# Experts 1 to 7 served in order of their token counts, in slots of fixed falling widths, instead of one width for all

## What was changed

Before slot 1 of the experts can be ordered, VectorE takes the eight counts, ranks experts 1 to 7 by them and writes, for each slot, the expert and the first row of each tile into a small table (`plan_order`). Slot number 2 then serves the expert with the most tokens in 448 columns, the next one in 432, and so on in steps of 16 down to 352. The sync engine reads the table for the addresses of weights and rows and issues the loads of rows, which ScalarE issued before. The table rows behind the counts are no longer blanked for all experts early in the kernel (eight transfers); a blank row block is scattered behind each expert's last row once counts are known, expert 0's with the last tile of tokens and the other seven behind the first slot's work of GpSimd. Whatever does not fit a slot's width goes to the loop of extra slots, whose plan (`plan_more`) allows for the new widths.

```diff
@@ -37,12 +37,12 @@
     CT = -(-CH // P)
     CHUNKS = -(-N // CH)
     NA = 2 * P
-    MORE = N // (CH + 1) + 1
+    STEP = 16
+    RANKS = E - 1
+    MORE = E + 1
     TAB = E + MORE
-    SLOTS = [(0, 0, NA), (0, NA, CH - NA)] + [(k, 0, CH) for k in range(1, E)]
+    SLOTS = [(0, 0, NA), (0, NA, CH - NA)] + [(k + 1, 0, CH - STEP * k) for k in range(RANKS)]
     LAST = len(SLOTS) - 1
...
-
-            k, at, _ = SLOTS[s]
+            done = 16 * sum(tiles(i) for i in range(min(s, LAST + 1) if isinstance(s, int) else LAST + 1))
+            return done if isinstance(s, int) else s * 64 - (64 * E - done)
+
+        def load_rows(eng, s, ready):
+
+            src = [routed[bass.ds(eng.value_load(first_row[0:1, s, t:t + 1], min_val=0, max_val=E * REG), P), :]
+                   for t in range(tiles(s))]
+            ready()
             for t in range(tiles(s)):
-                row0 = k * REG + at + column(s, t)
-                eng.dma_start(x_tiles(s)[:, t, :], routed[row0:row0 + P, :]).then_inc(rows_in, 16)
+                eng.dma_start(x_tiles(s)[:, t, :], src[t]).then_inc(rows_in, 16)
 
         def x_place(s, c):
...
@@ -564,10 +575,11 @@
 
             def load_slot(j, pieces=range(EPC)):
 
-                if isinstance(j, int):
-                    expert = slice(j, j + 1)
+                if isinstance(j, int) and j == 0:
+                    expert = slice(0, 1)
                 else:
-                    expert = bass.ds(sp.value_load(slot_of[0:1, bass.ds(j, 1)], min_val=0, max_val=E - 1), 1)
+                    at = first_of[0:1, j + 1:j + 2] if isinstance(j, int) else slot_of[0:1, bass.ds(j, 1)]
+                    expert = bass.ds(sp.value_load(at, min_val=0, max_val=E - 1), 1)
                 for i in pieces:
...
@@ -591,17 +603,33 @@
             early = NT - TPG
             for q in range(2):
                 sp.wait_ge(scattered[q], 16 * (1 + (early + 1 - q) // 2))
-            load_static(sp, 0)
+            sp.wait_ge(plan_early, 1)
+            load_rows(sp, 0, lambda: None)
             load_slot(0)
+
+            def all_scattered():
+                sp.wait_ge(first_pad, 16)
+                for q in range(2):
+                    sp.wait_ge(scattered[q], 16 * (NT // 2 + 1))
+
+            sp.wait_ge(plan_slots, 1)
             load_slot(1, range(RING))
-            for q in range(2):
-                sp.wait_ge(scattered[q], 16 * (NT // 2 + 1))
-            load_static(sp, 1)
-            load_slot(1, range(RING, EPC))
-            for j in range(2, E):
-                load_slot(j)
+            load_rows(sp, 1, all_scattered)
+            for k in range(1, E):
+                s = k + 1
+
+                def rows_free():
+                    sp.wait_ge(toks_kept, s)
+                    sp.wait_ge(x_turned, s * KC)
+                    if k == 1:
+                        sp.wait_ge(pads_out, 16 * (E - 1))
+
+                if k > 1:
+                    load_slot(k, range(RING))
+                load_rows(sp, s, rows_free)
+                load_slot(k, range(RING, EPC))
             last = last_slot(sp)
-            sp.wait_ge(stored, E * 64)
+            sp.wait_ge(stored, transfers(LAST + 1))
             run_more(sp, load_slot, last, True)
             sp.sem_inc(ended, 1)
...
@@ -684,14 +714,10 @@
                     if G == 0:
                         for kind, j in pieces_at(POOL_LO_AT, f):
                             make_lo(kind, j)
-                    if G == 0 and 0 <= f - BLANK_AT < E:
-                        blank_rows(f - BLANK_AT)
                 if not ahead:
-                    plan_constants()
+                    blank_pad()
                 norms(G, 0)
                 norms(G, 1)
-                if G == 0:
-                    pool.wait_ge(blank, 16 * E)
                 if not ahead:
...
@@ -701,7 +727,9 @@
                     hidden_step(G + 1, 0)
                     scatter(G, half, 2)
                 else:
-                    hidden_lo(0, lambda f: scatter(G, half, 2) if f == 1 else None)
+                    hidden_lo(0, lambda f: last_scatter(G, half) if f == 1 else None)
+                    for e in range(1, E):
+                        pad(e, pads_out)
 
...
-                pool.wait_ge(consts, 18)
-                g.memset(tile_at[:, CT - 1:CT], float(CH - P)).then_inc(consts, 1)
-
-            def blank_rows(e):
-
-                rows = routed[e * REG:e * REG + CH, :].rearrange("(p r) n -> p r n", r=4)
-                pool.dma_start(rows, row[0:BLANK, 0, :].unsqueeze(1).to_broadcast([BLANK, 4, ROW])).then_inc(blank, 16)
+                g.memset(slot_e[:, 0:1], 0.0).then_inc(consts, 1)
+
+            def blank_pad():
+
+                pool.wait_ge(hlo_ready, NG * FC + 2)
+                g.memset(pad_rows[:, 0:DM], 0.0).then_inc(pad_row, 1)
+                g.memset(pad_rows[:, DM:ROW].bitcast(I32), NO_TOKEN).then_inc(pad_row, 1)
+
+            def last_scatter(G, half):
+
+                pool.wait_ge(pad_row, 2)
+                pool.wait_ge(pads_ready, 1)
+                pool.sem_inc(begun, 1)
+                pad(0, first_pad)
+                scatter(G, half, 2)
 
             def tokens_of(s):
...
                     output_rows(0, 0)
             for c in range(KC):
                 rows_hi(1, c)
-            act.wait_ge(toks_kept, 2)
-            load_static(act, 2)
             output_rows(0, 1)
             for s in range(1, LAST):
...
                 keep_output(s, 1)
                 output_rows(s, 0)
                 rows_hi(s + 1, 2)
-                if s + 2 <= LAST:
-                    act.wait_ge(toks_kept, s + 2)
-                    load_static(act, s + 2)
                 keep_output(s, 2)
                 output_rows(s, 1)
             hidden_out_of_psum(LAST, lambda f: output_rows(LAST - 1, KC - 1) if f == 1 else None)
...
+            def plan_first():
+
+                dve.wait_ge(consts, 22)
+                plan_link(ve.tensor_copy(early_count[:, :], filled[0:1, 0:1]))
+                ve.tensor_scalar(redo, early_count[:, :], float(NA), None, ALU.is_lt)
+                plan_link(ve.tensor_scalar(first_f[:, 0:1], early_count[:, :], float(NA), None, ALU.is_ge))
+                plan_link(ve.tensor_scalar(first_f, tile_at[:, 0:2], float(-E * REG), first_f[:, 0:1], ALU.add, ALU.mult))
+                ve.tensor_scalar(first_row[:, 0, 0:2], first_f, float(E * REG), None, ALU.add).then_inc(plan_early, 1)
+                plan_link(ve.tensor_scalar(key, wide, float(-P), None, ALU.add))
+                ve.tensor_tensor(cols[:, 1:LAST, :], key.unsqueeze(2).to_broadcast([1, RANKS, CT]),
+                                 tile_at.unsqueeze(1).to_broadcast([1, RANKS, CT]), ALU.min)
+                plan_link(ve.tensor_scalar(cols[:, 0, :], tile_at, float(NA), float(CH - P), ALU.add, ALU.min))
+
+            def plan_order():
+
+                plan_link(ve.tensor_tensor(count[:, 0:E], filled[0:1, :], reg0, ALU.subtract))
+                ve.tensor_copy(slot_n[:, 0:1], count[:, 0:1])
+                plan_link(ve.scalar_tensor_tensor(out=key, in0=count[:, 1:E], scalar=float(E), in1=ids[:, 1:E],
+                                                  op0=ALU.mult, op1=ALU.subtract))
+                square = lambda a: a.unsqueeze(1).to_broadcast([1, RANKS, RANKS])
+                plan_link(ve.tensor_tensor(larger[:, :, :], square(key), key.unsqueeze(2).to_broadcast([1, RANKS, RANKS]), ALU.is_gt))
+                plan_link(ve.tensor_reduce(rank_e, larger[:, :, :], AX_X, ALU.add))
+                plan_link(ve.tensor_tensor(ranked[:, :, :], square(rank_e), ids[:, 0:RANKS].unsqueeze(2).to_broadcast([1, RANKS, RANKS]),
+                                           ALU.is_equal))
+                plan_link(ve.tensor_tensor(rank_m[:, :, :], ranked[:, :, :], square(ids[:, 1:E]), ALU.mult))
+                ve.tensor_reduce(slot_e[:, 1:LAST], rank_m[:, :, :], AX_X, ALU.add)
+                plan_link(ve.tensor_tensor(larger[:, :, :], ranked[:, :, :], square(count[:, 1:E]), ALU.mult))
+                plan_link(ve.tensor_reduce(slot_n[:, 1:LAST], larger[:, :, :], AX_X, ALU.add))
+                to_tiles = lambda a: a.unsqueeze(2).to_broadcast([1, LAST, CT])
+                ve.tensor_tensor(here_s[:, :, :], to_tiles(slot_n), cols[:, :, :], ALU.is_gt)
+                plan_link(ve.scalar_tensor_tensor(out=rows_s[:, :, :], in0=to_tiles(slot_e), scalar=float(REG), in1=cols[:, :, :],
+                                                  op0=ALU.mult, op1=ALU.add))
+                ve.tensor_copy(first_of[:, 1:LAST + 1], slot_e)
+                plan_link(ve.scalar_tensor_tensor(out=rows_s[:, :, :], in0=rows_s[:, :, :], scalar=float(-E * REG), in1=here_s[:, :, :],
+                                                  op0=ALU.add, op1=ALU.mult))
+                ve.tensor_scalar(first_row[:, 1:LAST + 1, :], rows_s[:, :, :], float(E * REG), None, ALU.add).then_inc(plan_slots, 1)
+
...
                 else:
                     put(b, G, half, 2)
+
```

(117 more changed lines are left out.)

24 lines of the change are left out of this document (7 added, 17 removed).

## What the kernel has to compute

```python
def _moe2_ref(x, expert_emb, tau, w1, w2):      # x (3072, 384), w1 (8, 384, 1024), w2 (8, 1024, 384)
    ...
    logits = xn @ en.T / tau
    expert_idx = np.argmax(logits, axis=1)
    ...
    gate_w = probs[np.arange(N), expert_idx]
    out = np.zeros((N, D), dtype=np.float32)
    for e in range(E):
        mask = expert_idx == e
        if not mask.any():
            continue
        h = np.maximum(x[mask] @ w1[e], 0.0)
        out[mask] = gate_w[mask, None] * (h @ w2[e])
    return out
```

## The kernel as it stood

| | before |
|---|---|
| time, median of 3 runs | 836.72 us (835.65 to 838.83) |
| the profiled execution: time / span | 842.1 us / 840.2 us |
| TensorE matmul busy | 812.3 us (97%) |
| TensorE weight load busy | 773.9 us (92%) |
| VectorE busy | 430.1 us (51%) |
| ScalarE busy | 282.4 us (34%) |
| GpSimd busy | 377.8 us (45%) |
| mean DMA rate | 103 GB/s |
| mean granted clock of TensorE | 0.988 |

### One profiled run, no edit

The page is one execution under the profiler, slowest core; times in us unless marked ns, Lnnn a source line. Parts: engine busy times, 40 slices in busy tenths (PEclk is TensorE's granted clock), DMA queues, the critical chain, the costliest instruction groups (busy, mean ns, idle before and its releaser), DMA issues. The chain is left out here.

```text
span 840.2 us, 17824 instructions
## 1 busy us (share of the span) xinstructions
PE 812.3 (97%) x7379; PEld 773.9 (92%) x7379; DVE 430.1 (51%) x1079; ACT 282.4 (34%) x583; POOL 377.8 (45%) x397
## 2 busy tenths in 40 slices
PE   6899899999999999999999999999999999999996
PEld 5788799999999999999999999998999999999995
DVE  6666355355445545536546444168486446356110
ACT  2334232232223223223223223353453353353340
POOL 3597336427417516615615533315362453452453
PEclk8999899999999999999999999999999999999999
DMA  9979302302212212212211201244556346334001
GB/s 280 280 205 308 97 29 79 98 20 87 85 34 87 60 50 78 78 50 78 79 41 54 69 1 52 72 145 142 156 160 188 105 120 203 109 124 134 25 3 57
DMA packets 79474, 86.56 MB, mean 103 GB/s; under 512 B 5640, under 2 KB 75984, under 8 KB 79392
## 3 DMA queue, kind: packets, MB, share of 16 engines
q1 hardware_dynamic: 67712, 62.88, 25.3%
q0 software_dynamic: 4960, 15.17, 5.4%
q10 hardware_dynamic: 6720, 7.36, 3.0%
HBM read 70.22 MB, written 15.95 MB: 103 GB/s over the span
## 5 line engine op out<-in xcount | busy, mean ns | idle before, releaser
L1521 PE MATMUL ps<-x_groups,weights 128*128 128x384 f32 x1728 | 318.5, 340 | 2.3 <-POOL weights L677 2.3
L1521 PEld LDWEIGHTS ps<-x_groups,weights 128*128 128x128 f32 x1728 | 299.5, 189 | 4.7 <-issue 2.8
L708 POOL TENSOR_TENSOR hT<-gate,hT 128x384 fp32r<-128x384 f32 x96 | 105.5, 1102 | 130.7 <-ACT hT L854 125.1
L1542 PE MATMUL ps<-weights,hT 128*128 128x392 f32 x864 | 160.8, 344 | 0.0
L1542 PEld LDWEIGHTS ps<-weights,hT 128*128 128x128 f32 x864 | 152.5, 188 | 0.4
L762 POOL TENSOR_TENSOR hT<-first_room,hT 128x448 fp32r<-128x448 f32 (+2 forms) x72 | 81.2, 1131 | 128.0 <-ACT hT L932 127.9
L1587 PE MATMUL ps<-x_groups,weights 128*128 128x448 f32 (+2 forms) x648 | 123.3, 348 | 0.0
L1234 DVE TENSOR_TENSOR gate<-ps,gate 128x384 f32<-128x384 f32 x96 | 53.5, 557 | 133.4 <-PE ps L1521 126.9
L1587 PEld LDWEIGHTS ps<-x_groups,weights 128*128 128x128 f32 x648 | 110.8, 189 | 7.3 <-ACT x_groups L922 0.2
L1610 PE MATMUL ps<-hT,weights 128*128 128x448 f32 (+2 forms) x576 | 110.7, 347 | 1.5 <-POOL hT L762 1.4
L1610 PEld LDWEIGHTS ps<-hT,weights 128*128 128x128 f32 x576 | 97.1, 189 | 8.2 <-POOL hT L762 2.3
(11 more groups left out here) (210 smaller groups left out, 925.1 us busy)
## 6 DMA issues: line engine op xcount, KB each, us to landing
staged<-in_moe_w SPq DMA_DIRECT2D x32, 384.0 KB, 3.7
h_f<-in_moe_w SPq DMA_DIRECT2D x16, 384.0 KB, 3.7
A_room<-in_moe_w SPq DMA_DIRECT2D x16, 384.0 KB, 3.7
routed<-row POOLq DMA_DIRECT2D x8, 673.8 KB, 10.4
weights_room<-routed ACTq DMA_DIRECT2D x28, 192.5 KB, 2.9
rk_raw<-in_rt SPq DMA_DIRECT2D x21, 256.0 KB, 3.6
rk_raw<-in_kt SPq DMA_DIRECT2D x21, 256.0 KB, 4.0
v_in<-in_v SPq DMA_DIRECT2D x22, 192.0 KB, 2.4
```

Source lines behind the costliest of these rows:

```text
L708: g.tensor_tensor(hT_lo[:, f, :], gate[:, f % 2, :], hT_hi[:, f, :].bitcast(F32), ALU.subtract).then_inc(hlo_ready, 1)
L1521: ins = te.matmul(ps[:, bank[f % 2], 0:GT], wt[:, c, fs], x[:, half, c, :], start=(c == 0 and m == 0), stop=(c == KC - 1 and m == 2))
L1542: ins = te.matmul(ps[:, BX2[i], 0:XW], h[:, f, ts], wt[:, f, :], start=(f == 0 and m == 0), stop=(f == FC - 1 and m == 2))
```

## Timing with the edit

Run time went down by 1.4%.

The changed kernel takes 825.82 us (median of 4 runs, 824.3 to 827.75), the kernel before 837.37 us (median of 4, 835.65 to 838.83): a ratio of 0.9862, with a 95% interval of 0.9839 to 0.9886, so 11.6 us less.

The account below looks back on a forecast made before the run. The prediction took TensorE to bound the expert stage, busy 30.00 of 30 us. From 836.7 us it took 25 us for work left out and added 7 us of waiting: 819 us, range 808 to 831 us.

Parts of the forecast that it names:

- The main cause of the gain: Expert stage on TensorE: widths 448 down to 352 drop 336 columns over seven experts; with related savings, 25 us less.
- the last output loop: Last expert slot on TensorE: three tiles instead of four save a quarter of its 17.1 us, 4.3 us.
- the hidden products: Expert matmuls on TensorE: 72 x 336 columns at 0.45 ns a column, 10.8 us less.
- the output products of the first six slots: Expert matmuls on TensorE: 72 x 240 columns at 0.45 ns a column, 7.7 us less.
- the transposes: Expert stage on TensorE: fewer tiles to transpose in three slots, about 2 us less by estimate.
- the price of knowing the order late: Ahead of slot 1: second expert's weights wait for ranking and VectorE's splits; some 10 us delay, 7 us TensorE wait.
- the blank rows left out early touch nothing on TensorE's path: Early kernel: leaving out the early writes of blank rows was claimed not to affect TensorE's path; no time counted.
- The way to the other side: Extra-slot loop: a count above its rank's width runs nine rounds, some 55 us each, about 1,310 us; slower had 0.13.

## Looking back

### Why the prediction was right, and where its parts were off

Forecast were 819 us, with a range of 808 to 831 us, and faster; measured were 825.8 against 837.4 us. The direction and the range held: the narrower slots gave 25.7 us, almost as forecast, the blank rows no longer written early some 4 us more, and waits and a fallen clock around slot 1 took about 18 us back, where 7 were forecast. The 6.8 us between forecast and result are the difference of two larger errors.

**The main cause of the gain was forecast rightly.** The prediction took 336 columns off TensorE at a pace of 0.45 ns a column, read from matmuls of 448 and 256 columns before, with a quarter of the last output loop and some transposes, 25 us in all. With all seven slots set back to 448 columns and everything else of the change kept, the kernel took 851.5 us: the widths are worth 25.7 us, more than the whole gain of 11.6 us. The terms hold one by one: TensorE's busy time in that run, less that in the changed kernel, is 11.1 us for the hidden products (forecast 10.8), 7.8 us for the output products of the first six slots (7.7), 4.4 us for the last output loop (4.3) and 1.6 us for the transposes (2, an estimate without a row behind it). TensorE was busy in 30.00 of 30 us in the middle of the expert stage before and after, so the time that was left out there came off the end.

**The step that failed most: the price of knowing the order late.** The prediction saw that the second expert's weights could no longer be fetched ahead, and counted 7 us of waiting ahead of slot 1. The results sum to about 18 us: 837.4 - 25.7 for the widths - 4.3 for the blank rows that are no longer written early (see below) would be 807.4 us, and the kernel took 825.8. In the traces the stretch from the experts' first hidden product to slot 2 went from 40.1 to 57.5 us. The prediction priced VectorE's work (the ranking and six splits) and overlooked the sync engine, whose waits and orders came one behind another. The change had put the row loads of slot 2 between the first four and the last four weight pieces of the second expert. These row loads wait until slot 1's rows are turned (586.6 us) and until the seven blank blocks behind the other experts have landed (588.2 us); pieces five and six stood behind them, were ordered at 591.7 us, and VectorE, which had to split both before it made slot 1's low halves (the second part of the split operand), was idle for 10.5 us. With only the order of these two loads exchanged the kernel took 816.6 us, 9.3 us less, and TensorE's wait for the low halves went from 10.9 to 2.4 us. Its waits ahead of slot 1 were then 6.2 us in all, near the 7 that were counted, but 3.8 of them were for slot 1's rows, which the prediction had not priced.

**The second part of that price.** Once TensorE had stood idle, its granted clock fell to 0.50, and slot 1's hidden products, 72 matmuls of 192 columns, took 12.1 instead of 8.7 us. This term was missing. With the order mended, slot 1's rows still came 3.8 us late. Three loads then fell into the same 15 us: the second expert's weights, of which four pieces had been ordered by 564 us before, slot 1's rows, and the blanks, which had been written before 90 us; the DMA engines were busy at 0.99. With the order mended and slot 2 given the weights of expert 1 whichever rows it held, so that they could be ordered before the counts were known, the kernel took 813.7 us, and the stretch to slot 2 43.4 us. With the order mended and the blank blocks left out instead, the early blank transfers back in their place, it took 819.7 us, and the stretch 45.7 us. Both together gave 814.1 us and 42.4 us against the 40.1 us of before. By the time, too, little is left: the kernel before less the widths would be 837.4 - 25.7 = 811.7 us. What is left is no more than what the clock still cost slot 0's output products there (12.8 instead of 10.1 us), so those runs show no price of the ranking itself beside the late weights; why the clock falls there stays open.

**The step that was wrong in kind: "the blank rows left out early touch nothing on TensorE's path".** They did. Eight transfers of 674 KB each filled the DMA engines between 50 and 90 us, while weights and inputs of tiles were being fetched; in the trace of before TensorE waited 4.6 us for one input, and its clock fell to 0.82:

```profile
PE ps L1450 <- DMA A_room<-in_v_swap: 4.6, 1, 4.6
...
80.00:90.00 10.00, 5.42 (x67) 4.98 (x66) 2.81 (x6) 3.04 (x5) 6.62 (x6) 0.82 0.85 252
```

With these transfers put back into the changed kernel it took 830.2 us, 4.3 us more, and the wait was there again with 4.9 us. The size is less sure than the direction: the intervals of the two ratios to before overlap, and two further kernels with the same transfers show no such wait in their traces, but lose only 2 to 3 us by the first output product of the dense layer. The two executions that show the wait took longer than the medians of their kernels (842.1 us against 837.4, and 833.5 against 830.2), so it may come in some executions only; that was not shown. The prediction looked only at what waited for the blanks, not at what shared the engines with them.

**The way to the other side did not come.** As the strongest way to a slower kernel the prediction had named a count above the width of its rank, which runs the loop of extra slots, for about 1,310 us. No count exceeded the width of its rank: the trace after shows 29 stores of rows, one for each tile of the fixed slots, so the loop of extra slots did not run.

```profile
L806 POOL DMA_INDIRECT out<-weights_room,Z x29 | 28.7, 988 | 13.0 <-issue 6.4 <-ACT weights_room L1013 5.9
```

That lies in the counts of this input, which the prediction did not know.

The two errors had opposite signs: 18.4 - 7 = 11 us too little for the wait, and 4.3 + 0.7 = 5 us too little for the gain, from the blanks and the widths. That they offset each other is luck: without the gain from the blanks, which the prediction had denied, the time was 830.2 us, 0.8 us inside the range.

### What to carry to other kernels

A kernel that is bound by one engine gains the work that it leaves out on that engine (here 25.7 us for slots narrower by 336 columns in all), but making the order depend on data moves loads from earlier times to the one moment when the data are known; count what then meets there on the DMA engines, and not only the few operations that make the decision. Where one sequencer both waits and issues, read its program like a queue: a wait put in for one load held the loads behind it here, and the exchange of two loads gave 9.3 us; so what is needed first should stand first. Traffic that nobody waits for can still be on the path if it shares the DMA engines with loads that the bound engine waits for.

### What the runs showed of the hardware

The clock made waits cost more than their length. In the changed kernel TensorE stood for 3.3 us and then for 10.9 us, and its granted clock was 0.50 from 585 to 605 us, the lower of its two levels (1.2 instead of 2.4 GHz), which cost another 3.4 us in slot 1's hidden products. With waits of 3.8 and 2.4 us, which are less than half as long, it fell to 0.50 as well, and the same products took 12.6 us. The Trainium skill, "TensorE: Matmul & The Clock Gate", Part 1 (The HAM clock gate), says that a monitor gates TensorE's clock by how busy the engine has been recently, between a half and a full rate; the traces agree, with 0.50 where TensorE had stood idle and 1.00 where it was full (660 to 690 us).

The hidden products hardly got cheaper from 256 to 192 columns: 72 of them took 8.9 us at 256 and 8.7 us at 192 columns, both at the full clock, about 0.12 us each, while from 448 down to 352 columns they fell from 15.0 to 12.0 us. So slot 1's hidden products gain 0.2 us from being 64 columns narrower than slot 0's. Widths between 256 and 352 columns were not run.
